# A last layer that runs by token pairs, with its weights' block sums split ahead of time and kept in DRAM

### What is the reference?

```python
# 1 attention, 4 batches x 8 heads x 576 x 64, local and strided masks -> x (2304, 512)
# 2 mixture of 8 experts, P (2304, 8) from 8 Sinkhorn rounds over softmax-like logits
for e in range(E):
    h = np.maximum(x @ w1[e], 0.0)          # (2304, 1024)
    out += P[:, e:e + 1] * (h @ w2[e])      # (2304, 512)
# 3 gated layer, d_ff = 1536
rms = np.sqrt(np.mean(x * x, axis=-1, keepdims=True) + 1e-06)
xn = x / rms * rms_g
g = xn @ w_gate
silu = g * (1.0 / (1.0 + np.exp(-g)))
val = xn @ w_val
return (silu * val @ w_out).astype(np.float32)
```

### What does the change do?

1. The last layer runs pair by pair: pair 0 with all 12 units, then pair 1, then pair 2. So every step has another unit's weights.
2. So that these need no sums and splits then, each of the 12 units is loaded in two halves of 128 columns during 24 expert steps (the first step of units 2 to 25), summed, split, and both parts stored in DRAM tensors `kept_hi` and `kept_lo`. In the last layer SP loads them straight into the operand buffers, of which there are now two sets (`wa`, `wb`), with a fourth w2 slot. The second set lies where pair 2's x was.
3. The last expert's four units run first with pair 0 alone (steps 84 to 87), and are then loaded and split a second time for pairs 1 and 2 (steps 88 to 95). Pair 0's turn happens in steps 89 to 95, pair 1's in steps 96 to 104, pair 2's in 108 to 116, in small pieces.
4. In the last layer the outputs of two steps go into one PSUM sum, and are added to `acc` once: three outputs of six matmuls per step.
5. The low parts and the product that GpSimd made in a last-layer step are VectorE's now. The z bank alternates between two; the transposes of the turn use one bank (`misc[0]`) where they used two.
6. The finished pairs are stored while the next one runs.

The diff, cut to its core:

```diff
+def unit_of(s):
+    if s < CYCLE:
+        return s // TP
+    if s < REST:
+        return FETCH_CYCLE + s - CYCLE
+    return FETCH_CYCLE + (s - REST) // (TP - 1) if s < MOE else UNITS_MOE + (s - MOE) % KC
+SPLIT_FIRST = 2
+SPLITS_LAST = {SPLIT_FIRST + i: i for i in range(2 * KC)}
+SQUARES = [REST + 1, MOE, MOE + KC]
+SUMS = {0: {SQUARES[0] + 3: (0, 4)}, 1: {SQUARES[1] + 3: (0, 2), SQUARES[1] + 4: (2, 4)}, ...}
+SPLITS = {0: {SQUARES[0] + 4: (0, 3), SQUARES[0] + 5: (3, 5), SQUARES[0] + 6: (5, 7)}}
+for n_pair in (1, 2):
+    SPLITS[n_pair] = {SQUARES[n_pair] + 5 + i: (2 * i, min(2 * i + 2, 7)) for i in range(4)}
...
+        def keep_half(f):                                   # SP
+            i = SPLITS_LAST[f]
+            u, c = divmod(i, 2)
+            sp.wait_ge(w1_ready, NPROD * (f + 1))
+            for k in range(2):
+                src = stream[stream_row(UNITS_MOE + u, k)].rearrange("p (h n) -> p h n", h=2)
+                sp.dma_start(half_raw[:, 2 * k:2 * k + 2, :], src[:, :, c * P:(c + 1) * P]).then_inc(half_loaded, 16)
+            sp.wait_ge(half_ready, NPROD * i + 4)
+            sp.dma_start(kept_hi[u][:, 2:6, n], half_hi[:].bitcast(fp32)).then_inc(half_kept, 16)
+            sp.dma_start(kept_lo[u][:, 2:6, n], half_lo[:, 4:8, :].bitcast(fp32)).then_inc(half_kept, 16)
+            sp.wait_ge(half_ready, NPROD * i + 7)
+            ...
+            sp.wait_ge(half_kept, 96 * (i + 1))
...
+        for q in range(TP * KC):                            # SP, last layer
+            g = W2_MOE + q
+            sp.wait_ge(w2_ready, g - 1)
+            load_w2(g)
+            if q == 0:
+                ...
+            else:
+                sp.wait_ge(prod_done, NPROD * (MOE + q - 1))
+                hi, lo = w1_of(MOE + q)
+                sp.dma_start(hi[:].bitcast(fp32), kept_hi[q % KC]).then_inc(last_loaded[q % 2], 16)
+                sp.dma_start(lo[:].bitcast(fp32), kept_lo[q % KC]).then_inc(last_loaded[q % 2], 16)
+            for p in range(TP - 1):
+                if q == (p + 1) * KC + 4:
+                    store(p)
...
+        def half_high(f, n):                                # ACT
+            if n == 0:
+                act.wait_ge(half_summed, 4 * i + 4)
+                act.wait_ge(w2_ready, 2 * f + 1)
+            if n == 4:
+                act.wait_ge(half_kept, 96 * i + 32)
...
+        def last_layer_step(s):                             # ACT
+            snap(s, 0); h_high(q - 1, 0); sigmoid(q, 0); snap(s, 1)
+            more_x(s, 0); snap(s, 2); more_x(s, 1); w2_high(W2_MOE + q)
+            sigmoid(q, 1); more_x(s, 2); h_high(q, 1); more_x(s, 3)
...
+        def last_layer_step(s):                             # DVE
+            product_0(q - 1); h_low(q - 1, 1); early_x(s)
+            add(s, 0); h_low(q - 1, 0); evac(s, 0)
+            ...
+            evac(s, 1); more_x(s, 0); add(s, 1); evac(s, 2); evac(s, 3)
+            w2_low(W2_MOE + q); more_x(s, 1); product_1(q); evac(s, 4); evac(s, 5)
...
         def product(s, o, to, first):                       # PE
+            if q == 0:
+                pe.wait_ge(first_loaded[o], 32)
+            if q > 0 and o == O_A11:
+                pe.wait_ge(last_loaded[q % 2], 32 * ((q + 1) // 2))
...
-            else:
-                pe.wait_ge(silu1_done, s - MOE)
+            elif s >= MOE + 2:
+                pe.wait_ge(silu1_done, s - MOE - 1)
```

More of the change, by code:

```diff
@@ L199, in build @@
     misc = [bank(6), bank(7)]
+    z_sw = [z_bank, bank(7)[:, 0:T]]
     def sem(name):
@@ L672, in _ @@
                 nc.scalar.activation(plan[:], plan[:], ACT.Exp, bias=top[:, 3:4]).then_inc(plan_exp, 1)
-            if s - (MOE - 1) in range(TP):
-                for i in range(2, 6):
-                    xt(s - (MOE - 1), i)
-            if p == TP - 1 and u + 1 < UNITS:
-                w1_high(u + 1, 2)
-                w1_high(u + 1, 3)
-            if moe:
-                relu(s, 2)
-            else:
-                act.wait_ge(prod_done, NPROD * s + 6)
-                nc.scalar.activation(h_tmp[:, s % 2, C22, :], z_bank, ACT.Sigmoid).then_inc(sig_done, 1)
@@ L708, in _ @@
+            relu(s, 2)
+            more_x(s, 2)
+            if fetch:
+                w1_high(f + 1, 4)
+                w1_high(f + 1, 5)
+            relu(s, 3)
+            if fetch:
+                w1_high(f + 1, 6)
+            if split:
+                for n in range(4, NPROD):
+                    half_high(f, n)
+            more_x(s, 3)
             if s in range(TP * FC // 2, TP * FC // 2 + TP):
                 scale_first(p)
+        def last_layer_step(s):
+            q = s - MOE
+            snap(s, 0)
+            if q:
+                h_high(q - 1, 0)
+            sigmoid(q, 0)
+            snap(s, 1)
+            more_x(s, 0)
+            snap(s, 2)
+            more_x(s, 1)
+            w2_high(W2_MOE + q)
+            sigmoid(q, 1)
+            more_x(s, 2)
+            h_high(q, 1)
+            more_x(s, 3)
@@ new lines, in more_x @@
+        def more_x(s, k):
+            for p in range(TP):
+                if s == SQUARES[p]:
+                    for i in ((0, 1), (2,), (3, 4), (5,))[k]:
+                        square(p, i)
+                if s - SQUARES[p] in (1, 2):
+                    xt(p, DC * (s - SQUARES[p] - 1) + k)
+                first, end = SPLITS[p].get(s, (0, 0))
+                if first + k < end:
+                    x_high(TP + p, first + k)
+        for s in range(STEPS):
+            if s < MOE:
+                moe_step(s)
+            else:
+                last_layer_step(s)
@@ L991, in _ @@
-            if s:
-                evac(s, 5)
-            if fetch:
-                w1_low(u + 1, 6)
-            if before in range(TP):
-                mean_square(before, 0)
-            if now in range(TP):
-                for o in range(NPROD):
-                    x_low(TP + now, o)
+                w1_low(f + 1, 2)
+                w1_low(f + 1, 3)
+            if split:
+                for n in range(4):
+                    half_low(f, n)
+            evac(s, 3)
+            small_work(s, 3)
@@ new lines, in moe_step, with product_0 @@
+            low(s, 2)
+            if fetch:
+                w1_low(f + 1, 4)
+                w1_low(f + 1, 5)
+            evac(s, 4)
+            add(s, 2)
+            low(s, 3)
+            evac(s, 5)
+            if fetch:
+                w1_low(f + 1, 6)
+            if split:
+                for n in range(4, NPROD):
+                    half_low(f, n)
+            more_x(s, 1)
+        def product_0(q):
+            add(MOE + q, 2)
+            dve.wait_ge(silu0_done, q + 1)
+            dve.wait_ge(added, 3 * (MOE + q) + 3)
+            nc.vector.tensor_tensor(gv[:, q % 2, VAL0, :], gv[:, q % 2, VAL0, :], gv[:, q % 2, SIG0, :],
+                                    ALU.mult).then_inc(swiglu_done, 1)
@@ new lines, in more_x @@
+        def more_x(s, k):
+            for p in range(TP):
+                if s == SQUARES[p] and k == 1:
+                    mean_square(p, 0)
+                first, end = SPLITS[p].get(s, (0, 0))
+                for o in range(first, min(first + 1, end)) if k == 0 else range(first + 1, end):
+                    x_low(TP + p, o)
+        for s in range(STEPS):
+            if s < MOE:
+                moe_step(s)
+            else:
+                last_layer_step(s)
+        product_0(TP * KC - 1)
@@ L1001, in _ @@
+        h_low(TP * KC - 1, 1)
+        h_low(TP * KC - 1, 0)
+        for k in range(GROUPS):
+            evac(STEPS, k)
     @block.tensor
@@ L1238, in _ @@
             product(s, O_A22, y_up, False)
-            if s:
-                outputs(s, 5)
+            outputs(s, 5)
             between(s, 5)
+        for k in range(GROUPS):
+            outputs(STEPS, k)
     ctx.close()
```

612 lines of the change are left out of this document (352 added, 260 removed).

### What does the profiler show before the change?

The page is one execution under the profiler, slowest core; times in us unless marked ns, Lnnn a source line. Parts: engine busy times, 40 slices in busy tenths (PEclk is TensorE's granted clock), DMA queues, the critical chain, the costliest instruction groups (busy, mean ns, idle before and its releaser), DMA issues.

```text
span 2138.9 us, 28004 instructions
## 1 busy us (share of the span) xinstructions
PE 2070.7 (97%) x10852; PEld 1858.5 (87%) x10852; DVE 1339.3 (63%) x2330; ACT 726.1 (34%) x1573; POOL 329.3 (15%) x357
## 2 busy tenths in 40 slices
PE   8999999999999999999999999999997699999998
PEld 7889898889899898989989899898987588888887
DVE  6765775566555665656556565655656676676666
ACT  5642234223223332332233233233225533333332
POOL 2730100000000000000010000001002433333332
PEclk9999999999999999999999999999999899999999
DMA  6300000000000000000000000000010000000002
GB/s 209 129 1 20 21 21 25 30 21 25 20 20 20 21 34 21 25 21 20 20 20 27 28 21 24 20 21 20 21 34 15 1 16 30 15 30 16 30 16 89
DMA packets 34515, 65.36 MB, mean 31 GB/s; under 512 B 3952, under 2 KB 5968, under 8 KB 34384
## 3 DMA queue, kind: packets, MB, share of 16 engines
q1 hardware_dynamic: 34384, 63.57, 9.3%
HBM read 58.84 MB, written 4.72 MB: 30 GB/s over the span
## 4 chain that ended last, share of the span: by engine, by line
PE 89%; DVE 5%; POOL 3%; ACT 2%; issue 1%; DMA 0%; DVEq 0%; POOLq 0%; SPq 0%; ACTq 0%
PE ps L1090 28%; PE ps L1091 28%; PE ps L1089 28%; PE ps L1054 2%; POOL wa_raw L444 2%; PE ps L1025 1%; POOL x_raw L422 1%; PE ps L1041 1%; DVE x_lo L764 1%; DVE wa_lo L775 1%; DVE acc L834 1%; ACT acc L603 1%; PE ps L1016 1%; DVE h_sum L842 0%; PE ps L1064 0%
## 5 line engine op out<-in xcount | busy, mean ns | idle before, releaser
L1089 PE MATMUL ps<-x_hi,wa_hi 128*128 128x384 f32 x1848 | 628.1, 340 | 51.2 <-DVE x_lo L764 27.9
L1090 PE MATMUL ps<-x_lo,wa_hi 128*128 128x384 f32 x1848 | 626.6, 339 | 0.0
L1091 PE MATMUL ps<-x_hi,wa_lo 128*128 128x384 f32 x1848 | 624.4, 338 | 0.0
L1091 PE MATMUL ps<-w_hi,h_lo 128*128 128x512 f32 x1368 | 542.5, 397 | 0.0
L1090 PE MATMUL ps<-w_lo,h_hi 128*128 128x512 f32 x1368 | 540.5, 395 | 0.0
L1089 PE MATMUL ps<-w_hi,h_hi 128*128 128x512 f32 x1368 | 534.1, 390 | 3.7 <-DVE w_lo L780 2.7
L827 DVE SCALAR_TENSOR_TENSOR acc<-ps,plan,acc 128x512 f32<-128x512 f32 x504 | 377.0, 748 | 139.5 <-PE ps L1091 139.4
L1089 PEld LDWEIGHTS ps<-x_hi,wa_hi 128*128 128x128 f32 x1848 | 350.4, 190 | 90.6 <-issue 29.1
L1090 PEld LDWEIGHTS ps<-x_lo,wa_hi 128*128 128x128 f32 x1848 | 350.3, 190 | 28.0
L570 ACT ACTIVATE h_sum<-ps 128x384 f32<-128x384 f32 x396 | 193.3, 488 | 484.0 <-PE ps L1091 483.9
L1091 PEld LDWEIGHTS ps<-x_hi,wa_lo 128*128 128x128 f32 x1848 | 350.3, 190 | 0.0
(11 more groups left out here) (111 smaller groups left out, 1285.6 us busy)
## 6 DMA issues: line engine op xcount, KB each, us to landing
raw<-stream SPq DMA_DIRECT2D x164, 256.0 KB, 3.0
out<-acc SPq DMA_DIRECT2D x18, 256.0 KB, 2.0
v_sb<-v_loc SPq DMA_DIRECT2D x8, 390.0 KB, 3.1
v_sb<-v_str SPq DMA_DIRECT2D x8, 319.9 KB
q_sb<-q_str SPq DMA_DIRECT2D x8, 315.0 KB, 3.7
k_sb<-k_str SPq DMA_DIRECT2D x8, 315.0 KB, 3.9
k_sb<-k_loc SPq DMA_DIRECT2D x8, 304.0 KB, 4.1
q_sb<-q_loc SPq DMA_DIRECT2D x8, 288.0 KB, 3.6
```

The source lines that it names most:

```text
L1089: nc.tensor.matmul(out_ap, a_hi, b_hi, start=first, stop=False, **free)
L1090: nc.tensor.matmul(out_ap, a_hi, b_lo, start=False, stop=False, **free)
L1091: return nc.tensor.matmul(out_ap, a_lo, b_hi, start=False, stop=last, **free)
```

### What were the times without the change?

| what | value |
|---|---|
| median of 3 runs | 2140.06 us (2139.9 to 2142.98) |
| the profiled execution, its own time | 2140.75 us |
| its span, from the first instruction to the last | 2138.9 us |
| busy PE / DVE / ACT / POOL | 97% / 63% / 34% / 15% |
| mean granted TensorE clock | 0.99 |
| matmuls and transposes on PE | 10852 |

### What was predicted before the run?

TensorE, busy 97% of the span, was taken as the bound, with only idle time to win. From step 95 455.6 us, plus 6.1 before it, less 514.4 gives -52.7: forecast 2087.5 us, range 2079 to 2098.

### Faster or slower?

Faster: a run takes 2.5% less time than it did.

The changed kernel takes 2086.03 us (median of 4 runs, 2084.93 to 2088.33) against 2140.3 us of the kernel before in runs beside it (2139.9 to 2142.98): a ratio of 0.9746, interval 0.9735 to 0.9758. It is 54.3 us faster; 52.7 were forecast. The profiled execution took 2086.26 us with a span of 2084.5.

A forecast was written before the change was run, and what follows sets the result against it.

The forecast's parts named there:

- The floor: Steady last-layer step: 7 products and 6 half-size outputs at TensorE's pace take 11.47 us; priced at 11.55 for 36 steps.
- Wait (1): Last-layer step, second snapshot: ScalarE must read the bank within one product, 0.85 us against 1.04; fits by 0.2 us.
- wait (2): Every second last-layer step: first output needs the fresh low part, ready at 2.0 us against 2.09; 0.1 us charged to 18 steps.
- The norm: Turn, two steps per pair: 2.6 us on VectorE before the first add makes S1 0.65 us late; 2.6 us over 4 last-layer steps.
- The last expert by pairs: Steps 84 to 95: VectorE has room, 13.0 of 15.64 us busy in step 93; 2 us charged together, range nothing to 8.
- Half-splits: 24 expert steps: stores land in time for the next first snapshot, 18.2 against 19.1 us; hidden, at most 1.1 us each.
- Step 13: Step 13, 18.6 us before: three high parts of step 12 stand before ScalarE's scaling of acc; 2 us later, on the path.
- The kept loads: Last-layer steps: split weights land in 8.2 us, within the one step of 11.5 us they have; hidden with 3 us to spare.
- 2: Rival, last-layer step: chain at S1 and the first output longer than added up, 11.8 not 11.55 us; 2098 to 2106; chance 0.12.
- 5: Rival, the turn: pairs' preparation still ends after the product needing it, 25 to 35 us come back; 2112 to 2122; chance 0.04.
- 3: Rival, 24 expert steps: 512-byte-run stores land late and the snapshot behind holds TensorE, 1.1 us each; about 2113 us; chance 0.10.
- 4: Rival, last layer: kept weights come late, a step lasts as long as its load; slower than before from 13.0 us; chance 0.04.

### Why was the prediction right, and where it was not?

The time lies 1.5 us from the forecast, and the mechanisms are those that it named. Part of the closeness is luck: four terms were off by 2 to 6 us and cancel. "All that can be won is idle time" was not so: some 15 us came from the clock. The sum holds them all the same, since it prices the turn's steps like undisturbed ones. That the turn's waits went because its work was spread is read from the trace; no run puts the turn back into one place, or the last expert back to its old order, by itself. The terms, with what they measured:

| term of the sum | forecast | measured |
|---|---|---|
| steps 96 to 130, with 2 pairs' transposes, norms, x_low | 414.5 us | 407.65 |
| of these, a steady step | 11.55 | 11.46 to 11.48 |
| norms, 4 steps | 2.6 | 0 |
| x_low, 4 steps | 2.4 | 0.9 |
| step 131 with the tail | 24.95 | 25.84 (27.4 at a clock of 0.94) |
| steps 84 to 95 over 12 x 15.64, less 2.64 of transposes | 2.0 | 7.7 |
| 24 half-splits | 0 | 0 (step 7: 0.14) |
| step 13 | +2.0 | +0.6 by the kernel without half-splits (-0.1 against before) |

- **The floor and the idle time** were right. The steady step was priced at the undisturbed step of before, the conservative end of a range that began at 11.47; it is the lower end that came. That is 35 x 0.09 = 3.1 us.
- **Wait (1) and (2)**: "It fits by 0.2 us" held for the second snapshot. The chain of wait (2) takes 1.9 us (step 122, above) against 2.0 forecast, and TensorE comes at 2.08: it fits, and the price of 0.1 us was too high. Its margin is 0.2 us, and each thing that was put ahead of it showed: an x_low ahead of the products costs 0.23 us in steps 102, 104, 114 and 116 (0.6 forecast), an accumulation 0.6 us in the single-output kernel.
- **The norm** was priced at 2.6 us, with 0.587 us for an operation. That is a mean of 18, of which 15 took 0.48 us and three 0.93 to 1.23, each of these beside a GpSimd operation. The kernel before, VectorE with three operations in a row and GpSimd beside them, and then VectorE of the changed kernel in step 97:

```profile
1660.25 2.01 DVE L865 TENSOR_SCALAR acc<-acc,rinv 128x512 f32<-128x512 f32 x3
...
1660.18 1.01 POOL L496 TENSOR_TENSOR h_tmp<-h_sum,h_tmp 128x384 f32<-128x384 f32 x1 [6.95 <-ACT h_tmp L646]
```

```profile
1665.07 1.28 DVE L1108 TENSOR_SCALAR acc<-acc,rinv 128x512 f32<-128x512 f32 x3
```

  The norm holds VectorE for 2.1 us (1664.28 to 1666.42) and the second snapshot isn't late: it is done at 1667.82, and the product that needs it starts at 1668.27, three transposes having been put ahead of it. Steps 97, 98, 109 and 110 are longer than 11.46 by 1.26 to 1.37 us, which is the transposes' 1.32.
- **The last expert by pairs** is the step that failed most: "There is room" was judged by VectorE's busy time, 13.0 of 15.64 us. It has room (12.11 busy in step 85), but the second w2 chunk stands behind the end of the boundary step's queue, and the first output of the next step needs it. Moving it won 4.9 of the 7.7 us, which shows the cause. The excess of steps 90 to 92 (1.4 us beyond the transposes) stayed, and its cause is open. In step 92, the fullest one (12.71 busy, where step 93 was forecast at 13.0 and has 10.92), GpSimd makes the x sums, and VectorE's work beside them is stretched: w_lo of the changed kernel, 0.69 us elsewhere, took

```profile
1593.50 1.68 DVE L1026 TENSOR_TENSOR w_lo<-raw,w_hi 128x512 fp32r<-128x512 f32 x1
```

  That this is what step 92 pays for was not tested.
- **Half-splits**: the margin held, but two of its steps were wrong. A store's issue took 0.4 to 0.5 us, not 1.7, and it landed after 2.4 to 2.8 us, not 2.0; and behind the wait for the landing TensorE misses the w2 chunk before it misses the snapshot. SP's queue of the changed kernel in step 57:

```profile
1042.32 0.38 SPq L512 DMA_DIRECT2D kept_hi<-half_hi  x1
1042.75 0.51 SPq L513 DMA_DIRECT2D kept_lo<-half_lo  x1
```

- **Step 13**: the three high parts do push the scaling on ScalarE, but they last 0.6 us, not 2. ScalarE of the changed kernel:

```profile
334.71 0.69 ACT L754 ACTIVATE half_hi<-half_raw 128x128 fp32r<-128x128 f32 x3
335.31 3.77 ACT L831 ACTIVATE acc<-acc,plan 128x512 f32<-128x512 f32 x6
```

  The kernel that keeps no splits has the same step without them: its wait for w_lo is 2.0 us instead of 2.6, and the step takes 17.90 instead of 18.48. So they cost 0.6 us. Why the kernel before, also without them, waits 2.7 us and takes 18.61 stays open. In other executions the step took 20.06 us with step 15 at 18.19 in place of 19.76, the same sum. A lower clock falls into the one or the other; the window of step 13 in the kernel with single outputs and low parts on GpSimd, to be read against the changed kernel's 18.48 at 1.00:

```profile
334.55:354.61 20.06, 17.50 (x80) 15.59 (x78) 9.29 (x18) 8.22 (x18) 0.00 (x0) 0.91 0.22 73
```

  So "near 20.5 us" in the list of signs is met in those executions, for another reason than the one forecast.
- **The kept loads** land 6.4 to 6.8 us after issue, some 7.3 us after their release (8.2 forecast, 7 to 9 in the list of signs). The Trainium skill, DMA: Bandwidth & Descriptors, Latency and other measured facts, gives 2 us of HBM access latency at high load; added to the forecast's 8.2 us that is an estimate of about 10 us. No load of this kernel shows it, with the queue at 180 to 200 GB/s over a step.
- **GpSimd and VectorE**: the Trainium skill, GPSIMD Engine Reference, Specifications, says that GpSimd's SBUF interfaces are shared with VectorE, with contention where a VectorE instruction has two SBUF inputs. The trace agrees, and far beyond the prediction's pair of 0.635 and 0.420 us: 1.94 beside x sums against 0.55 us. The 0.635 is itself a mean, of 18 operations of 0.41 to 0.48 us and ten of 1.01.
- **The alternate z bank** was counted as one cause that the h_tmp wait goes. It is worth nothing by the run with one bank; that the wait goes because VectorE's work ahead of the multiply went follows from this, and was not tried by itself.

Of the rivals, 2 and 5 didn't happen (no step of 11.8, no wait for x_lo), 3 needs stores about 2 us later, 4 about twice the traffic.

### What carries over to other kernels?

Price a stretch by the starts on the bounding engine, and take a floor seriously that reproduces one step to the digit. An engine with idle time is still late if what the bounding engine takes first in a step stands behind the end of the step before in its queue: ask for each step what stands there, not how full the queue is. Look at the clock before you call a difference of 1.5 us a wait. Take an operation's duration from a stretch in which the same neighbours are at work as will be then, and test parts of a change in pairs, since two of them may each look worthless or vital depending on the other.

### What did the runs show of the hardware?

- VectorE's 128x384 operations with two tensor inputs, both in SBUF, took 0.55 us alone, 0.86 us in the mean in steps with GpSimd's block sums, and 1.94 us beside its x sums (2.0 us each). Those that read PSUM kept their 0.55 us. The norm's scaling, with one large input in SBUF, took 0.48 us alone and 0.93 to 1.23 beside a GpSimd operation.
- Loads of 896 KB with 7168 bytes for each partition went at 395 to 470 GB/s for most of the time that two were in flight (the DMA view of step 101; landed 6.4 to 6.8 us after issue), where the kernel's start had shown 311. With copies in DRAM among them the queue gave 328 GB/s over a step.
- A store of 256 KB in 512-byte runs was issued in 0.38 to 0.51 us and landed in 2.4 to 2.8 us (medians).
- TensorE's granted clock fell to 0.79 in a step behind one in which it was busy for 11.63 of 15.89 us, and stayed at 1.00 through a last layer in which it was busy all the time. Dips to 0.91 in step 13 or 15 and to 0.94 in the last step are the 1.5 us by which executions of like kernels differ there.
- In ten kernels that are alike up to step 84, step 16 began at 387.8 to 390.4 us. From there to step 84 everything repeated to 0.02 us a step, and so did steps 96 to 130 in those that leave the last layer alone.
